# The last layer of a three-layer kernel: block products in another order on other PSUM banks, and a VectorE add out of PSUM in place of a ScalarE copy and a GpSimd add

**Trace summary.** One profiled execution on the slowest core, in us unless ns is written; L12 is line 12 of the kernel. 1 busy time (PEld: TensorE's weight loads), 2 busy tenths in 40 slices (PEclk: granted clock), 3 DMA queues, 4 the chain that ended last, 5 costly groups with the idle time before them and its releaser, 6 DMA issues.

```text
span 831.5 us, 18590 instructions
## 1 busy us (share of the span) xinstructions
PE 801.3 (96%) x6804; PEld 723.3 (87%) x6804; DVE 446.5 (54%) x771; ACT 383.6 (46%) x749; POOL 552.9 (66%) x497
## 2 busy tenths in 40 slices
PE   6999998989999999999999999989999998999996
PEld 6888887989999999999788889968888996888896
DVE  7787888412222222245766668157666815766630
ACT  1455554134444443446555554345555534555531
POOL 5788776135555545564887855888876588887654
PEclk9899999899999999999999999999999999999999
DMA  8786662547547655541122122322221132222211
GB/s 179 172 193 154 155 156 80 157 139 176 145 128 192 155 128 162 144 124 30 58 71 73 58 58 72 109 95 68 76 59 57 60 122 96 58 73 70 58 39 66
DMA packets 166384, 88.61 MB, mean 107 GB/s; under 512 B 87589, under 2 KB 164005, under 8 KB 166309
## 3 DMA queue, kind: packets, MB, share of 16 engines
q1 hardware_dynamic: 163016, 77.83, 36.2%
q0 software_dynamic: 3072, 9.45, 3.0%
q10 hardware_dynamic: 221, 0.32, 0.1%
HBM read 72.99 MB, written 14.59 MB: 105 GB/s over the span
## 4 chain that ended last, share of the span: by engine, by line
PE 81%; POOL 6%; issue 5%; DVE 3%; DMA 2%; ACT 1%; SPq 1%; POOLq 0%; ACTq 0%; DVEq 0%
PE bank L1477 8%; PE bank L1479 8%; PE bank L1478 8%; PE s_banks L1477 4%; PE s_banks L1478 4%; PE s_banks L1479 4%; PE y_banks L1535 4%; PE y_banks L1537 4%; PE y_banks L1536 4%; PE bank L1535 3%; PE bank L1536 3%; PE bank L1537 3%; PE y_banks L1452 3%; PE s_banks L1416 3%; PE s_banks L1535 2%
## 5 line engine op out<-in xcount | busy, mean ns | idle before, releaser
L647 POOL TENSOR_TENSOR w_lo<-raw,w_hi 128x768 fp32r<-128x768 f32 x64 | 118.1, 1845 | 122.2 <-ACT w_hi L1142 120.6
L1027 DVE SCALAR_TENSOR_TENSOR h_lo<-bank,h_hi 128x416 fp32r<-128x416 f32 x64 | 37.9, 592 | 143.2 <-ACT h_hi L1205 143.2
L1205 ACT ACTIVATE h_hi<-bank 128x416 fp32r<-128x416 f32 x64 | 33.1, 518 | 130.9 <-PE bank L1479 130.9
L710 POOL TENSOR_TENSOR wg_lo<-comb,wg_hi 128x512 fp32r<-128x512 f32 x36 | 46.7, 1296 | 48.1 <-ACT wg_hi L1227 48.1
L1535 PE MATMUL y_banks<-xc,wg_hi 128*128 128x512 f32 x168 | 66.4, 395 | 2.7 <-ACT c_snap L1294 1.6
L1477 PE MATMUL bank<-xT_hi,w_hi 128*128 (+1 forms) x192 | 67.8, 353 | 0.0
L1479 PE MATMUL bank<-xT_hi,w_lo 128*128 (+1 forms) x192 | 67.7, 353 | 0.0
L1478 PE MATMUL bank<-xT_lo,w_hi 128*128 (+1 forms) x192 | 67.3, 351 | 0.0
L1537 PE MATMUL y_banks<-xc,wg_lo 128*128 128x512 f32 x168 | 66.1, 393 | 0.0
L1536 PE MATMUL y_banks<-xc,wg_hi 128*128 128x512 f32 x168 | 66.0, 393 | 0.0
L721 POOL TENSOR_TENSOR u<-u,c_snap 128x512 f32<-128x512 f32 x36 | 46.7, 1297 | 22.4 <-DVE u L1086 22.4
(11 more groups left out here) (260 smaller groups left out, 2349.6 us busy)
## 6 DMA issues: line engine op xcount, KB each, us to landing
raw<-in_moe_w_dram SPq DMA_DIRECT2D x128, 192.0 KB, 2.9
raw_f<-in_moe_w_val_dram SPq DMA_DIRECT2D x36, 192.0 KB, 2.6
raw_f<-in_moe_w_gate_dram SPq DMA_DIRECT2D x36, 192.0 KB, 2.8
raw_f<-in_moe_w_out_dram SPq DMA_DIRECT2D x36, 192.0 KB, 3.1
raw_f<-in_moe_w_out_dram SPq DMA_DIRECT2D x12, 576.0 KB, 3.9
x_sorted<-zeros SPq DMA_DIRECT2D x8, 625.6 KB
k_in<-in_k_dram SPq DMA_DIRECT2D x24, 192.0 KB, 3.0
r_in<-in_r_dram SPq DMA_DIRECT2D x24, 192.0 KB, 3.7
```

The lines of the kernel that those rows point to most:

```text
L647: pool.tensor_tensor(w_lo[:, f, :], raw[:, f % RAW, 0:WC], w_hi[:, f, :].bitcast(F32), ALU.subtract).then_inc(w_split, 1)
L710: pool.tensor_tensor(wg_lo[s % 2][:, GATES * P:WG], flat(comb[:]), wg_hi[s % 2][:, GATES * P:WG].bitcast(F32), ALU.subtract).then_inc(f_lo ...
L1027: dve.scalar_tensor_tensor(h_lo[:, f % 4, :], bank[f % 2][:, 0:W], 0.0, h_hi[:, f % 4, :].bitcast(F32), ALU.max, ALU.subtract).then_inc(h_ ...
```

**Timings so far.**

| what | value |
|---|---|
| time, median of 3 runs | 832.0 us |
| the profiled execution's own time | 833.34 us |
| its span | 831.5 us |
| mean granted TensorE clock | 0.988 of full speed |
| TensorE matmul busy | 801.3 us (96%) |
| VectorE busy | 446.5 us (54%) |
| ScalarE busy | 383.6 us (46%) |
| GpSimd busy | 552.9 us (66%) |
| chain that ended last, TensorE's share | 81% |

**Computes.**

```python
def reference(**kwargs):
    attn_out = _attn_ref(**attn_kwargs)
    x = np.ascontiguousarray(attn_out.transpose(0, 2, 1, 3)).reshape(B * S, H * D)
    x = _moe_ref(x=x, **moe_kwargs)
    return _moe2_ref(x=x, **moe2_kwargs)

def _moe2_ref(x, w_gate, w_val, w_out):     # x 3072x384, w_gate and w_val 384x1536, w_out 1536x384
    g = x @ w_gate
    silu = g * (1.0 / (1.0 + np.exp(-g)))
    val = x @ w_val
    return (silu * val @ w_out).astype(np.float32)
```

**Modification.** The third partial result of each step no longer goes through a ScalarE copy of bank C (`c_snap`) and a GpSimd add (`add_e`): VectorE adds bank C straight from PSUM into u3, and TensorE's further products into C wait for that addition and come last in the step. The products into A, B and D move forward, with WS3 into B standing directly behind WG1 into A. VectorE's order within a step changes with it, and the high and low parts of the second half's activation (`act1_high`, `act1_low`) move into the next step. GpSimd combines the weights of a slice one step earlier and stores one output tile in each of the first four steps of a unit in place of two in each of the first two; ScalarE copies the four output tiles together, late in the unit's first step. The output products of the second half wait bank by bank rather than for all four at once, on banks in another order.

```diff
--- before.py
+++ after.py
@@ -142,7 +142,7 @@
         a_snap = here("a_snap", [P, BN], F32)
         u2 = here("u2", [P, BN], F32)
         u3 = here("u3", [P, BN], F32)
-        c_snap = here("c_snap", [P, BN], F32)
+        x_sum = here("x_sum", [P, BN], F32)
         y_at = cursor[0]
         y_all = here("y_all", [P, KC, N + W], F32)
         late_at = cursor[0]
@@ -339,7 +339,6 @@
         xc_lo_made = sem("xc_lo_made")
         gv_mm = sem("gv_mm")
         a_snapped = sem("a_snapped")
-        c_snapped = sem("c_snapped")
         u2_made = sem("u2_made")
         u3_made = sem("u3_made")
         e_made = sem("e_made")
@@ -411,7 +410,7 @@
         def out0_bank(u, t):
             return bank[BANKS[(u + 1) % 2][t]]
 
-        OUT1_AT = (A_, C_, D_, B_)
+        OUT1_AT = (A_, D_, B_, C_)
 
         def out1_bank(u, t):
             return tile_bank(u, OUT1_AT[t])
@@ -419,7 +418,7 @@
 
         X_AT = {4: (0, 1), 5: (2, 3), 6: (4, 5), 7: (6, 7, 8)}
         X_HI, X_LO = slice(0, BN), slice(BN, 2 * BN)
-        XB11, XT2, XT1, XB21, XK0, XT3, XB22, XK1, XT4 = range(9)
+        XB11, XT2, XT1, XB21, XT3, XK0, XK1, XT4, XB22 = range(9)
         WV1, WV2, WG0, WG1, WG2, WS1, WS2, WS3, WS4 = range(9)
 
         def x_source(u, n):
@@ -429,7 +428,7 @@
             if n in at:
                 c, half = at[n]
                 return y_all[:, c, first + half * BN:first + (half + 1) * BN]
-            return {XT1: a_snap, XT2: u2, XT3: u3, XT4: c_snap}[n][:]
+            return {XT1: a_snap, XT2: u2, XT3: u3, XT4: x_sum}[n][:]
 
         def t_due(u, n):
 
@@ -715,11 +714,6 @@
                 pool.tensor_tensor(wg_lo[s % 2][:], raw_f[:, s % FFS, :], wg_hi[s % 2][:].bitcast(F32),
                                    ALU.subtract).then_inc(f_split, 1)
 
-            def add_e(i):
-                pool.wait_ge(u3_made, i + 1)
-                pool.wait_ge(c_snapped, i + 1)
-                pool.tensor_tensor(u3[:], u3[:], c_snap[:], ALU.add).then_inc(e_made, 1)
-
             pool.wait_ge(tables_made, 1)
             end = last_window(pool)
             for j, first, last in window_rounds(pool, end):
@@ -732,6 +726,7 @@
             lo_comb(0)
             lo_gates(0)
             lo_wo(0)
+            combine(1)
 
             def store_out(m, t):
                 pool.wait_ge(out_copied, BT * m + t + 1)
@@ -744,17 +739,15 @@
                 for f in range(FC2):
                     s = SLICES * u + f
                     if f + 1 < FC2:
-                        combine(s + 1)
                         lo_comb(s + 1)
                         lo_gates(s + 1)
-                        add_e(FC2 * u + f)
                         lo_wo(s + 1)
+                        if f + 2 < FC2:
+                            combine(s + 2)
                     else:
-                        add_e(FC2 * u + f)
                         lo_out(s + 1)
-                    if u and f < 2:
-                        for t in range(2 * f, 2 * f + 2):
-                            store_out(2 * u - 1, t)
+                    if u and f < BT:
+                        store_out(2 * u - 1, f)
                 s = SLICES * u + FC2
                 if not u:
                     pool.wait_ge(tokens_in, 16)
@@ -768,6 +761,7 @@
                     lo_comb(s + 4)
                     lo_gates(s + 4)
                     lo_wo(s + 4)
+                    combine(s + 5)
             for t in range(BT):
                 store_out(NB - 1, t)
 
@@ -1046,7 +1040,7 @@
                 dve.wait_ge(t_made, 4 * u + 1)
                 dve.tensor_tensor(u2[:], x1[:, BN:2 * BN], a_snap[:], ALU.subtract).then_inc(t_made, 1)
                 dve.wait_ge(t_made, 4 * u + 3)
-                dve.tensor_tensor(c_snap[:], x1[:, 0:BN], u2[:], ALU.subtract).then_inc(t_made, 1)
+                dve.tensor_tensor(x_sum[:], x1[:, 0:BN], u2[:], ALU.subtract).then_inc(t_made, 1)
 
             def x_low(u, n):
                 dve.wait_ge(xc_hi_made, 9 * u + n + 1)
@@ -1081,38 +1075,46 @@
                 dve.wait_ge(a_snapped, i + 1)
                 wait(dve, g1_made, i)
                 dve.tensor_tensor(u2[:], s_b, a_snap[:], ALU.add).then_inc(u2_made, 1)
-                dve.wait_ge(gv_mm, STEPS_GV * i + 5)
+                if f:
+                    act1_low(u, f - 1)
+                dve.wait_ge(gv_mm, STEPS_GV * i + 4)
                 wait(dve, v1_made, i)
                 dve.tensor_tensor(u3[:], s_b, a_snap[:], ALU.add).then_inc(u3_made, 1)
+                dve.wait_ge(gv_mm, STEPS_GV * i + 3)
+                dve.wait_ge(u3_made, i + 1)
+                dve.tensor_tensor(u3[:], s_c, u3[:], ALU.add).then_inc(e_made, 1)
                 dve.wait_ge(gv_mm, STEPS_GV * i + 6)
-                dve.wait_ge(u2_made, i + 1)
-                wait(dve, silu1_made, i)
-                dve.tensor_tensor(g1[:], s_c, u2[:], ALU.add).then_inc(g1_made, 1)
-                dve.wait_ge(gv_mm, STEPS_GV * i + 7)
                 dve.wait_ge(e_made, i + 1)
                 wait(dve, act1_hi_made, i)
                 wait(dve, act1_lo_made, i)
                 dve.tensor_tensor(v1[:], s_d, u3[:], ALU.add).then_inc(v1_made, 1)
-                dve.wait_ge(v1_made, i + 1)
-                dve.wait_ge(silu1_made, i + 1)
-                dve.tensor_tensor(v1[:], v1[:], silu1[:], ALU.mult).then_inc(act1_made, 1)
-                dve.wait_ge(gv_mm, STEPS_GV * i + 8)
+                dve.wait_ge(gv_mm, STEPS_GV * i + 7)
                 wait(dve, act0_hi_made, i)
                 wait(dve, act0_lo_made, i)
                 dve.tensor_tensor(v0[:], s_b, a_snap[:], ALU.add).then_inc(v0_made, 1)
                 dve.wait_ge(v0_made, i + 1)
                 dve.wait_ge(silu0_made, i + 1)
                 dve.tensor_tensor(v0[:], v0[:], silu0[:], ALU.mult).then_inc(act0_made, 1)
-                dve.wait_ge(act1_hi_made, i + 1)
-                dve.tensor_tensor(act1_lo[:, f, :], v1[:], act1_hi[:, f, :].bitcast(F32),
-                                  ALU.subtract).then_inc(act1_lo_made, 1)
+                dve.wait_ge(gv_mm, STEPS_GV * i + 8)
+                dve.wait_ge(u2_made, i + 1)
+                wait(dve, silu1_made, i)
+                dve.tensor_tensor(g1[:], s_c, u2[:], ALU.add).then_inc(g1_made, 1)
                 dve.wait_ge(act0_hi_made, i + 1)
                 dve.tensor_tensor(act0_lo[:, f % 2, :], v0[:], act0_hi[:, f % 2, :].bitcast(F32),
                                   ALU.subtract).then_inc(act0_lo_made, 1)
+                dve.wait_ge(v1_made, i + 1)
+                dve.wait_ge(silu1_made, i + 1)
+                dve.tensor_tensor(v1[:], v1[:], silu1[:], ALU.mult).then_inc(act1_made, 1)
+
+            def act1_low(u, f):
+                dve.wait_ge(act1_hi_made, u * FC2 + f + 1)
+                dve.tensor_tensor(act1_lo[:, f, :], v1[:], act1_hi[:, f, :].bitcast(F32),
+                                  ALU.subtract).then_inc(act1_lo_made, 1)
 
             for u in range(UNITS):
                 for f in range(FC2):
                     gate_val_steps(u, f)
+                act1_low(u, FC2 - 1)
                 if u + 1 < UNITS:
                     if u == 0:
                         dve.wait_ge(y_copied_act, (KC - 1) * (end + 1))
@@ -1275,6 +1277,11 @@
                 wait(act_e, out_stored[t], 16 * m)
                 act_e.copy(o_out[:, t, :], ps[:, 0:DM]).then_inc(out_copied, 1)
 
+            def act1_high(u, f):
+                act_e.wait_ge(act1_made, u * FC2 + f + 1)
+                wait(act_e, out1_tiles, BT * u)
+                act_e.copy(act1_hi[:, f, :], v1[:]).then_inc(act1_hi_made, 1)
+
             def gate_val_steps(u, f):
                 i = u * FC2 + f
                 s = SLICES * u + f
@@ -1284,40 +1291,33 @@
                 act_e.wait_ge(gv_mm, STEPS_GV * i + 1)
                 wait(act_e, v0_made, i)
                 act_e.copy(a_snap[:], tile_bank(u, A_)[:]).then_inc(a_snapped, 1)
-                if u and f == 0:
-                    for t in range(2):
-                        out_tile(2 * u - 1, t)
+                if f:
+                    act1_high(u, f - 1)
                 if more:
                     hi_comb(s + 1)
-                act_e.wait_ge(gv_mm, STEPS_GV * i + 3)
-                wait(act_e, e_made, i)
-                act_e.copy(c_snap[:], tile_bank(u, C_)[:]).then_inc(c_snapped, 1)
-                if more:
                     hi_gates(s + 1)
                 else:
                     hi_out(s + 1)
-                act_e.wait_ge(gv_mm, STEPS_GV * i + 4)
+                act_e.wait_ge(gv_mm, STEPS_GV * i + 5)
                 wait(act_e, act0_made, i)
                 act_e.activation(silu0[:], tile_bank(u, A_)[:], ACT.Silu).then_inc(silu0_made, 1)
                 if more:
                     hi_wo(s + 1)
                 if u and f == 0:
-                    for t in range(2, BT):
+                    for t in range(BT):
                         out_tile(2 * u - 1, t)
+                act_e.wait_ge(act0_made, i + 1)
```

(28 more changed lines are left out.)

**After the run.** Faster: a run takes 1.1% less time than it did.

The changed kernel takes 823.87 us (median of 5 runs, 818.62 to 824.74). Against 831.94 us before, the ratio is 0.9885 with a 95% interval of 0.9861 to 0.9908: 9.6 us less, with 7.6 to 11.6 us inside the interval. The ratio is taken over the fast executions of both kernels, without one of the five of before that took 1295.75 us, and so is not the quotient of the two medians, which are 8.1 us apart.

The account below looks back on a forecast made before the run. TensorE was taken to bound the last layer, so only its waits could be won: 832.0 - 6.7 = 825.3 us, forecast as 825.6 us to leave a little for a small new wait, range 823.5 to 830.5 us.

Parts of the forecast that it names:

- TensorE is the bound and its work does not change: Last layer: TensorE's matmuls run without gaps except for waits; eleven block products and twelve output matmuls a step stay.
- The sum, 6.7 us: Last layer: TensorE's waits of 1.6 + 1.6, 0.9 + 0.9 and 1.7 us all go, 0.8% of 832.
- The 0.3 us set aside for a new wait: Last layer: a little left for a small new wait, so the forecast was 825.6 us instead of 825.3 us.
- The wait for the copy of C comes because GpSimd is held up by the output stores: ScalarE stands behind the weights' cast, which waited 2.04 us for GpSimd; removing TensorE's waits wins 1.6 + 1.6 us.
- The 0.9 us waits are for a value that now comes before the step's last two products: First steps of the second and third unit: TensorE's waits for the first half's value go, 0.9 + 0.9 us.
- At the start of the second half's output products the first tile no longer waits for the value: Where the second half's output products begin, TensorE's waits go, counted as 1.7 us.
- GpSimd's add was off the path and VectorE has room for one more: Last layer: neither removing GpSimd's add nor giving VectorE one more addition counts in the sum.
- The slack and the way to the other side: Copy of A to second product into B: about 0.4 us slack; losing it in 36 steps costs 14.4 us, about 840 us.

**Why the prediction was right in its direction and short in its size.**

**What happened.** The kernel became faster by 1.15% (ratio 0.9885, 0.9861 to 0.9908), about 9.6 us; the last layer alone went from 435.7 to 426.8 us, 8.9 us less, in the traces. The main cause is that TensorE, which bounds the layer, no longer waits for the other engines: the time lost by the distances of its matmuls went from 9.6 us, in 13 waits, to 1.3 us. Several parts did it. In the steps in which it stores two output tiles GpSimd took 10.1 us, its waits left out, for a step that TensorE does in 9.7 us: with GpSimd's order changed alone, the layer took 431.4 us. With the waits for the second half's output products loosened as well it took 430.5 us, and only the full change took 426.8 us. Which of its other parts (the product order, VectorE's add, the copy and the add that are gone, ScalarE's order) gave how much of these last 3.7 us, no run shows.

**"TensorE is the bound and its work does not change": right.** With the lost time taken off, the layer is 426.1 us before and 425.5 us after.

**The sum, 6.7 us: the step that failed.** The prediction took what can be won from the idle time in the rows of nine of TensorE's waits. That is too small in two ways. It left out four waits of 0.2 us (13 in all have 7.4 us of idle time). Above all, a matmul's row is 0.39 us long where the next starts after 0.23 us, and idle time counts from the row's end: each wait costs 0.16 us more than its row shows, and the matmul behind it another 0.1 us. By distances the nine waits cost 8.1 us and all 13 cost 9.6 us. In a kernel made to wait 33 times, the rows showed 17.7 us of idle time and the layer was 26.0 us longer. With distances the sum is 9.6 us less the 1.3 us that stay, and 0.5 us for what follows the waits beyond that (0.1 us each, 13 before and 6 after): 8.9 us, which is what the layer gave. The 0.3 us set aside for a new wait were too little against the 1.3 us, which hides a part of the error.

**"The wait for the copy of C comes because GpSimd is held up by the output stores": right, but not whole.** With GpSimd's order changed alone these four waits went, with the copy still there. With only the stores spread, or only the combination made early, they went too and others of the same size came: 436.2 and 435.8 us, nothing gained. Early combination alone leaves the same work in GpSimd's two full steps, which are then late at its add. Spread stores alone move the combination onto VectorE's operations on two SBUF tiles, which take 1.29 us instead of 0.69, and ScalarE's copy of A comes late behind them.

**"The 0.9 us waits are for a value that now comes before the step's last two products": the outcome right, its cause not isolated.** With GpSimd's order and the output waits changed and everything else left, these waits stayed, and the full change removed them. In the kernel before, VectorE waited 0.81 us for GpSimd's add on the way to this value, and the add stood behind GpSimd's splits. The new product order and the missing add both act on that, and no run separates them.

**"At the start of the second half's output products the first tile no longer waits for the value": the outcome right, the reason wrong.** In the kernel before, loosening this wait gave 0.8 us of the 1.7 us counted, because TensorE then waited for output weights. In the changed kernel, one wait for all four banks again cost nothing (426.8 us). The value used to be late because VectorE's product of two SBUF tiles ran 2.37 us in place of 0.69 us while GpSimd did a split of 1152 columns, which came just then because it stood behind GpSimd's add. Without the copy and the add, even in the old product order, the split comes earlier, the product takes 0.69 us and this wait is gone.

**"GpSimd's add was off the path and VectorE has room for one more": the first half wrong, the second right with a condition.** The add was on the way to the 0.9 us waits and to the ones at the output products, and it was 1.3 us of GpSimd's overfull steps. VectorE has the room (57% busy after), but the add fits only with the later products into C: in the old product order it made TensorE wait 1.5 us in each of 36 steps and the kernel took 888.9 us.

**The slack and the way to the other side: right in kind.** The shortest distance, from the copy of A to the second product into B, was estimated to leave 0.4 us and left 0.5 us. It did not fail. With VectorE's sum for that product (u2) put behind one more operation it failed in 33 steps, by 0.79 us each, and the kernel took 849.6 us. That shows that a loss in this place is paid in full; a loss of 0.4 us a step, for which the prediction said 840 us, was not run.

**The variation.** The profiled executions differ by 14.7 us, 5.8 us of which lie ahead of the last layer in code that does the same. In that of before the granted clock was 0.78 for 5 us behind a wait of 2.9 us for gathered tokens, where the other, idle for 1.5 us, kept 1.00. Nothing of that belongs to the change.

**What to carry to other kernels.**

Where one engine is full, price a wait by the distance from one start to the next against the usual distance, not by the idle time in its row; with short overlapping instructions the rows here were short by a quarter and hid the last six gaps altogether. When a helper engine is late in a few steps, add up its own time for such a step first: moving one item inside an overfull step only moves the wait, and work taken off that engine counts even where it looks off the path. Look too at what the moved work then runs beside: here the combination, a store earlier, made VectorE's product 0.6 us longer. A change of order has to be tried part by part, since parts that gain nothing each (stores, combination) can gain together, and a part that looks like a gain (one add for a copy and an add) can cost 57 us in the old order.

**What the runs showed of the hardware.**

VectorE's operations on two SBUF tiles can get much longer while GpSimd adds or subtracts SBUF tiles, and those with one operand in PSUM do not. In the kernel before, `v<-v,silu` is 0.69 us alone and 2.37 us beside a GpSimd split, ending 0.55 us after it in each of three units; one of the sums of blocks of x, also on two SBUF tiles, takes 3.2 us beside the same kind of split in both kernels:

```profile
507.33 2.67 POOL L715 TENSOR_TENSOR wg_lo<-raw_f,wg_hi 128x1152 fp32r<-128x1152 f32 x1 [3.73 <-ACT wg_hi L1232]
507.37 3.18 DVE L1045 TENSOR_TENSOR u<-y_all 128x512 f32<-128x512 f32 x1
```

All of VectorE's sums out of PSUM in the last layer, 180 before and 216 after in the traces, took 0.68 to 0.69 us, the new one among them; 86 of the 180 lie wholly inside an operation of GpSimd. Beside an indirect store, VectorE's operations on two SBUF tiles keep 0.68 us as well (`act_lo` at 542.16 and 552.96 us of before). It is not only an operation that starts later that is held: with GpSimd's part put back in the changed kernel, the row of VectorE's product starts 0.10 us before the first of three combinations and still ends 0.57 us behind the third. It also goes the other way: a combination of 0.46 us takes 0.9 us where such an operation of VectorE began just before it.

The Trainium skill has this rule in SBUF — State Buffer, in the section on the two separate sides: the pair of ports that VectorE and GpSimd share is an exclusive lock for a VectorE operation with two SBUF inputs against a GpSimd operation that reads SBUF. The traces agree, and the 0.55 us from one's end to the other's is what they add. So in these traces an add that reads PSUM is steadier than one on two SBUF tiles, beside being one operation less.
